# Attention and two MLPs on one core: ScalarE's softplus table is loaded after the attention's last rounding, and a quarter of the first MLP block stands before the last tile's transposes

### What does this kernel compute?

```python
# B, H, S, D = 2, 8, 1152, 64; float32 throughout
q_pool = q.reshape(B, H, S // 2, 2, D).mean(axis=3)          # 576 queries per head
scores = (q_pool @ k.transpose(0, 1, 3, 2)) / sqrt(D)
attn = exp(scores - max(scores)); attn /= sum(attn) + 1e-9
x = attn @ v                                                  # then heads side by side: (B*576, 512)
h = x @ w_in                                                  # 512 -> 2048
y = (maximum(h, 0) + log1p(exp(-abs(h)))) @ w_out             # softplus, 2048 -> 512
yn = y / sqrt(mean(y * y) + 1e-6) * rms_g
g = yn @ w_gate                                               # 512 -> 1536
out = (g / (1 + exp(-g)) * (yn @ w_val)) @ w_out2             # silu gate, 1536 -> 512
```

### Which lines change?

On ScalarE the load of the softplus table moves from ahead of the last roundings of the attention to behind them. On TensorE the first of block 0's four contraction steps moves, with the waits of the block, ahead of the transposes of tile 8; the other three steps stay where the block was. The helper `up_part` gets a semaphore to signal and closes the accumulation where it holds the last step; its other uses don't hold the last step and are as before.

```diff
@@ ScalarE @@
             for i in range(PAIRS):
                 head_pair(i)
-            a.preload_act_table_set("softplus")
             side(PAIRS - 1, 0, 1)
             transposed_hi(NK - 2)
             guard(PAIRS - 1)
             side(PAIRS - 1, 1, 0)
             transposed_hi(NK - 1)
+            a.preload_act_table_set("softplus")
@@ TensorE @@
-                def up_part(n, ks):
-
-                    product(pair(n), n, [(k, k) for k in ks], x_of(xt_hi[b]), x_of(xt_lo[b]), ks[0] == 0, False, None)
+                def up_part(n, ks, sem=None):
+
+                    product(pair(n), n, [(k, k) for k in ks], x_of(xt_hi[b]), x_of(xt_lo[b]), ks[0] == 0,
+                            ks[-1] == NF - 1, sem)
...
                     values(1, 0)
-                    transposes(NK - 1)
                     pe.wait_ge(s_free.sem, s_free.more())
                     pe.wait_ge(w_ready.sem, w_ready.more())
                     pe.wait_ge(x_done.sem, x_done.more(NF))
-                    up(0, pair(0), h_full)
+                    up_part(0, range(1))
+                    transposes(NK - 1)
+                    up_part(0, range(1, NF), h_full)
                     pe.wait_ge(t_free.sem, t_free.more(len(GROUPS)))
                     pe.wait_ge(fold_ok.sem, fold_ok.more())
                     values(1, 1)
```

### What did one profiled run look like?

One profiled execution on the slowest core, in us unless ns is written; L12 is line 12 of the kernel. 1 busy time (PEld: TensorE's weight loads), 2 busy tenths in 40 slices (PEclk: granted clock), 3 DMA queues, 4 the chain that ended last, 5 costly groups with the idle time before them and its releaser, 6 DMA issues.

```text
span 690.2 us, 12258 instructions
## 1 busy us (share of the span) xinstructions
PE 675.2 (98%) x4980; PEld 665.8 (96%) x4980; DVE 368.9 (53%) x509; ACT 365.4 (53%) x612; POOL 371.3 (54%) x386
## 2 busy tenths in 40 slices
PE   4999999999999999999999999999999999999998
PEld 4999999999999989999999999999999999999997
DVE  3889898988989843431336454104442216454401
ACT  4888787887878866542334333224553224433310
POOL 5887977878788526443325434433433442543440
PEclk9999999999999999999999999999999999999999
DMA  7634527164371232232222332325233231323211
GB/s 175 161 82 120 128 62 189 30 162 97 94 161 30 79 94 77 77 92 77 77 77 79 90 85 85 92 78 150 88 82 87 80 89 45 102 84 93 83 55 69
DMA packets 31416, 64.87 MB, mean 94 GB/s; under 512 B 5248, under 2 KB 5888, under 8 KB 31360
## 3 DMA queue, kind: packets, MB, share of 16 engines
q1 hardware_dynamic: 29840, 61.36, 33.7%
q10 hardware_dynamic: 1520, 2.72, 1.2%
HBM read 61.67 MB, written 2.40 MB: 93 GB/s over the span
## 4 chain that ended last, share of the span: by engine, by line
PE 93%; ACT 2%; DVE 2%; DMA 1%; POOL 1%; issue 0%; SPq 0%; DVEq 0%; POOLq 0%
PE ps L763 21%; PE ps L761 20%; PE ps L760 20%; PE ps L723 10%; PE ps L710 10%; PE ps L700 6%; PE ps L701 6%; DMA q_raw<-in_qT 1%; ACT big_hi L408 1%; ACT prob L412 1%; DVE q_raw L635 1%; DVE prob L550 0%; PE ps L838 0%; DVE big_lo L557 0%; ACT w_hi L402 0%
## 5 line engine op out<-in xcount | busy, mean ns | idle before, releaser
L378 POOL TENSOR_TENSOR w_lo<-k_raw,w_hi 128x512 fp32r<-128x512 f32 x136 | 178.4, 1315 | 251.3 <-ACT w_hi L402 251.0
L760 PE MATMUL ps<-xt_hi,w_hi 128*128 128x288 f32 x640 | 178.1, 293 | 0.0
L761 PE MATMUL ps<-xt_lo,w_hi 128*128 128x288 f32 x640 | 178.0, 294 | 0.0
L763 PE MATMUL ps<-xt_hi,w_lo 128*128 128x288 f32 x640 | 137.0, 295 | 0.0
L402 ACT CAST w_hi<-k_raw 128x512 fp32r<-128x512 f32 x136 | 83.6, 615 | 98.6 <-PE ps L763 97.1
L761 PE MATMUL ps<-big_lo,w_hi 128*128 128x288 f32 x448 | 125.7, 295 | 0.0
L760 PE MATMUL ps<-big_hi,w_hi 128*128 128x288 f32 x448 | 125.3, 295 | 0.0
L761 PEld LDWEIGHTS ps<-xt_lo,w_hi 128*128 128x128 f32 x640 | 120.2, 188 | 0.1
L760 PEld LDWEIGHTS ps<-xt_hi,w_hi 128*128 128x128 f32 x640 | 120.2, 188 | 0.1
L550 DVE TENSOR_SCALAR_CACHE_REDUCE prob<-ps 128x1152 f32<-128x1152 f32 x72 | 97.7, 1356 | 26.1 <-PE ps L701 23.3
L408 ACT CAST big_hi<-ps 128x512 fp32r<-128x512 f32 (+1 forms) x144 | 89.1, 641 | 36.8 <-PE ps L710 35.8
(11 more groups left out here) (67 smaller groups left out, 867.5 us busy)
## 6 DMA issues: line engine op xcount, KB each, us to landing
k_raw<-in_w_stream SPq DMA_DIRECT2D x136, 256.0 KB, 2.6
k_raw<-in_kT SPq DMA_DIRECT2D x31, 288.0 KB, 4.5
q_raw<-in_qT SPq DMA_DIRECT2D x30, 288.0 KB, 5.6
v_raw<-in_v SPq DMA_DIRECT2D x16, 288.0 KB, 6.1
out_x<-prob ACTq DMA_DIRECT2D x8, 288.0 KB, 2.3
inv_wide<-inv_rows SPq DMA_DIRECT2D x8, 144.0 KB, 4.1
inv_wide<-inv_rows SPq DMA_DIRECT2D x8, 128.0 KB, 3.6
inv_rows<-row_cols SPq DMA_DIRECT2D x32, 1.1 KB
```

The costliest lines, as they stand in the source:

```text
L378: g.tensor_tensor(w_lo[:, s, :], w_raw[:, s, :], w_hi[:, s, :].bitcast(F32), ALU.subtract).then_inc(w_ready.sem, 1)
L760: mm(dst[:, half], wh, x_h[:, half], start=start, stop=False)
L761: mm(dst[:, half], wh, x_l[:, half], start=False, stop=False)
L763: done = mm(dst[:, half], wl, x_h[:, half], start=False, stop=stop)
```

### How long did it take before?

| | |
|---|---|
| Time, median of 3 runs | 695.07 us (693.26 to 696.99) |
| The profiled execution's own time | 692.09 us |
| Its span | 690.2 us |
| Granted TensorE clock | 0.999 |
| TensorE matmuls busy | 675.2 us (98%) |
| VectorE, ScalarE, GpSimd busy | 368.9, 365.4, 371.3 us (53%, 53%, 54%) |
| Chain that ended last | TensorE 93%, ScalarE 2%, VectorE 2%, DMA 1%, GpSimd 1% |
| TensorE's waits, in total | 8.3 us for the first keys, 1.4 us for VectorE's low parts in two waits (longest 1.1), 1.0 us for VectorE's maxima in two waits, twice 0.4 us elsewhere |

### What was expected?

TensorE was taken to bound the kernel, with only its pauses to win. One pause of 1.14 us, perhaps 1.3, less about 0.1 for a switch, gave 695.07 - 1.15 = 693.9 us, between 692.4 and 695.3.

### What happened to the run time?

The kernel needs nearly the same time, 0.28% less.

| | before | after |
|---|---|---|
| Time, median (20 runs each) | 694.2 us (693.2 to 696.99) | 692.34 us (691.28 to 694.13) |
| Ratio, 95% interval | | 0.9972 (0.9964 to 0.9979) |
| Profiled execution, own time and span | 692.09, 690.2 us | 692.13, 690.2 us |
| TensorE's waits for low parts (L710) | 1.4 us in two, longest 1.1 | 0.3 us in one |
| Granted TensorE clock | 0.999 | 0.999 |

The change makes the kernel faster by 1.9 us, between 1.5 and 2.5 (694.2 times 0.0021 and 0.0036). The median of before over 20 runs is 694.2 us, 0.9 us under that of the first three. The two profiled executions have the same span, so the gain isn't read from them; the seam is.

A forecast was written before the change was run, and what follows sets the result against it.

The forecast's parts named there:

- What sets the end: Whole kernel: TensorE holds 93% of the chain that ended last, is busy 98% of the span; only its pauses can be won.
- The load stands in the chain with its 1.28 us: ScalarE before the last tile's transposes: moving the softplus table's load brings copy, high part and low part about 1.3 us earlier.
- The size of the pause: TensorE before the last tile's transposes: one pause, 1.14 us, perhaps 1.3, less about 0.1 for one more switch.
- Two parts aimed at one pause: Before the last transposes: the moved load alone closes the pause; the quarter block, about 0.8 us, closes it a second time.
- What could come back: Behind the transposes: the last values' margin over their low parts falls from 1.4 to about 0.6 us; first softplus isn't held up.
- The rival: Last tile's rounding ends later, first softplus waits for its table: about 1.6 us return, 695.5 us; no chance of its own given.
- The range: Kernel time between 692.4 and 695.3 us, with chance 0.95 of staying within 0.5%.

### Why was the prediction right in its mechanism and too small in its size?

The main cause of the measured gain is that ScalarE's table load no longer stands in front of the chain copy, high part, low part that TensorE's last transposes wait for (the high part is ScalarE's rounding of the transposed probabilities, the low part VectorE's remainder; the low part frees the PSUM that the next transposes write). With the load alone moved, the 1.14 us pause before those transposes was gone and the seam between attention and MLP, from the start of the last matmul of one values product to the start of the first of the next, fell from 5.82 to 4.54 us. A second load put in front of the first made the pause longer by 1.29 us, the length of a load (1.28). With the whole change the seam is 4.32 us, 1.50 shorter, and the time fell by 1.9 us (1.5 to 2.5), from 694.2 to 692.34. In a second timing it fell by 0.7 us (692.72 to 692.01), with an interval that just reaches no change (0.9971 to 1.0002), while the seam in the trace was 1.51 us shorter again.

**What sets the end: right.** The prediction said that TensorE bounds the kernel and that only its pauses can be won. TensorE is busy for 98% of the span before and after, and the gain is a pause closed.

**The load stands in the chain with its 1.28 us: right.** ScalarE's instruction ahead of the load, in the trace of before:

```profile
244.08 0.63 ACT L402 CAST w_hi<-k_raw 128x512 fp32r<-128x512 f32 x1
```

In before the copy at 246.02 us began 1.31 us after ScalarE's instruction ahead of the load had ended (244.71); after, it is 0.03 us (245.29 to 245.32). The Trainium skill ("ScalarE: Activation LUTs", What ACT_TABLE_LOAD costs) puts about 1,380 ns of drain beside about 1,283 ns of load for a switch of sets. This trace agrees with the load and shows no such drain here: the load began 0.02 us behind the instruction ahead of it, and the next instruction 0.01 us behind the load.

**The size of the pause: the step that failed.** The sum took one pause of 1.14 us, perhaps 1.3, less 0.1 for one more switch between products and transposes, and used 1.15 us. Each of the three, as it was used, was off. The 1.14 us count from the modelled end of the last matmul; by the issue of the next, 0.12 us apart in this stretch, the pause was 1.42 - 0.12 = 1.30 us. A second wait of 0.26 us was missed, as the prediction held that there was one pause. It was inside one row, the nine transposes of 1.41 us, whose second group waits for its own low part (the group's weight loads stood idle for 0.25 us before it); without it they take 1.15. And the switch cost nothing that shows: the first MLP block took 0.06 us more in the seam (3.30 against 3.24), but it took 3.30 us uncut too, in a trace of the load alone moved, where the whole stage ran at the slower of two paces. So the seam gave 1.30 + 0.26 - 0.06 = 1.50 us where the sum had 1.15, and the 0.06 is pace. The measured 692.34 us lies 1.6 us below the forecast of 693.9 and just below its range (692.4 to 695.3). 0.9 of the 1.6 is the base: the median of before over three runs was 695.07, over 20 it is 694.2. About 0.35 is the seam, and the rest is within the scatter told below.

**Two parts aimed at one pause: nearly right, wrong at its end.** The prediction held that the quarter block only closes the pause a second time. With the quarter alone the seam fell by 0.77 us, with the load alone by 1.28 and 1.22, with both by 1.50. They overlap by about half a microsecond (1.28 + 0.77 - 1.50 = 0.55), but the quarter adds 0.2 to 0.3 us that the load alone leaves: with the load alone the transposes begin early enough to meet the second wait and take 1.40 us, with the quarter ahead of them 1.15.

**What could come back: right.** The forecast was that the last values still find their low parts ready and that the moved load doesn't hold up the first softplus. The low parts of the last tile end at 249.27 + 1.48 = 250.75 us, and the values that need them begin at 251.41, a margin of 0.66 us where about 0.6 was forecast. The table's load ends at 251.19, and the first softplus waits another 0.42 us for its product. The rival, that the first softplus would wait for its table and the kernel take 695.5 us, didn't happen.

**The range was too narrow.** TensorE's pace through long, never idle stretches differs between traces. In two traces of the same program on two chips, with the load alone moved, a block of 24 matmuls of the first MLP took 3.16 and then 3.23 us, and a block of the second 3.12 and then 3.16. A stage of 15 blocks at 3.23 us costs 1.0 us, and one of 24 at 3.12 gives back 1.0, each more than half of what the change is worth. TensorE's wait for the first keys differed too, from 8.1 to 9.3 us over the eight traces. The two timings of that program gave 0.9957 and 0.998 of before; those of the whole change gave 0.9972 and 0.9987. The 0.36 us between the seam's 1.50 and the measured 1.86 us are less than that scatter and have no cause of their own that a trace shows.

### What carries over to other kernels?

Load an activation table where ScalarE would otherwise wait and nothing behind it is needed soon: ahead of roundings that a PSUM bank's release hangs on, it cost its whole 1.28 us on the critical path. To size a pause, take the distance from issue to issue less the usual step, and compare the length of merged rows (nine transposes, 1.41 against 1.15 us) with their usual length, since a wait can hide in one; the row of their weight loads shows it. When a change is worth 0.2% of the time, read it from its own stretch of the trace, and time it on more than one chip before comparing variants.

### What did the runs show of the hardware that had not been expected?

A longer pause cost more than its length. With a second table load in front of the first, TensorE was idle for 2.43 us before the last transposes instead of 1.14. After 1.14 us its granted clock stayed at 1.00; after 2.43 us it fell to 0.50 soon after work had begun again and stayed low from some point in 250 to 251 us until one in 253 to 254, which cost 1.55 us beside the 1.29 us that the pause itself had grown. In 8 of that kernel's 12 executions the mean clock was 0.997 or 0.998, with a median time of 694.6 us, and in four it was 1.0, with 693.0.

In the first MLP's rising products and the second's gate and value products, six float32r matmuls of 288 columns take 0.78, 0.79 or 0.807 us at full clock, one of the three for a whole stage, with no idle time: 130, 132 or 134 ns for each. The Trainium skill ("TensorE: Matmul & The Clock Gate", Wait — 56ns, not 53.3ns?) has N ÷ 2.4 GHz plus about 2.5 ns from start to start of back-to-back matmuls, which gives an estimate of 122.5 ns for 288 columns. The traces here, where each matmul has a weight load of its own, lie 8 to 12 ns above that. What sets which of the three a stage gets is open; it wasn't tried.
